# Token lists from products on chip instead of buckets in DRAM, gate-scaled rows, another order on POOL, and expert weights rounded by ACT

## What was changed

- **Lists without DRAM.** `buckets`, its clearing, the scatters and the gather of names go. `places` also finds for each token how many whole 128s its rank has (`line`) and the rest (`spot`). `mark_spots` (DVE) makes for each 128 tokens a 128x128 table with a one at the token's spot (tiles 0 to 2 in blocks 0 to 2 of the last tile, 3 and 4 behind its last block, 5 behind its places). `slots` makes each token's slot and, in three rounds of eight columns, `parts`: in the slot's column the token's number, in two parts. `lists` (PE) adds up 24 products of the tables with `parts`, and DVE adds both halves to `ids`.
- **Rank products** take fp32r operands (`picked`, `upper`, `ones`).
- **Earlier choice, later turns.** Logits in block 2, `choose` in 3, `ranks` in 4, gates and places in 5, turns in 7 to 10, the store at SP's block 12. After the last tile two of the four turns come behind the ranks.
- **Scaled rows.** ACT multiplies the turned rows by the gate; the result in the expert slots is copied without it. (relu(g x W) = g relu(x W) for g > 0.)
- **Experts 0 and 1.** ACT rounds `we_h` from `raw_e`, 16 pieces of 128x768 in the last tile (`expert_hi`); the four POOL loads of it go. POOL's subtractions wait for one piece each. The last raw half is issued two blocks earlier.
- **Row gathers.** Eight with semaphores of their own, then groups of 8, each waited for only when the next has been issued.
- **Block end** with `no_gpsimd_drain=True`.

```diff
-FIRST = 3
+FIRST = 8
 GROUP = 8
+NGROUP = -(-NSLOT // GROUP)
...
-            if f == 6 + B and dt >= 1:
-                store_x1(dt - 1)
+            if f == 12 and dt >= 1:
+                store_x1(dt - 1, x1[:, :, :])
             if t == NCH - 1 and f in (12, 14):
                 expert_raw(0, f // 2 - 6)
-            if t == NCH and f in (6, 11):
-                expert_raw(1, f // 11)
-        store_x1(NCH - 1)
+            if t == NCH and f in (6, 9):
+                expert_raw(1, f // 9)
+        store_x1(NCH - 1, last_x1[:, :, :])
...
         def expert_lo(i):
             e, n, c = i // 8, i // 4 % 2, i % 4
-            if c == 0:
-                pool.wait_ge(raw_in[n], 16 * e + 16)
-                pool.wait_ge(hi_in[e][n], 16)
+            pool.wait_ge(cast_done, i + 1)
             cols = slice(W1 * n + PART * c, W1 * n + PART * (c + 1))
...
-        pool.wait_ge(blank_out, 32)
-        for t in range(NCH - 2):
-            give_names(t)
-        pool.wait_ge(y_out, 32 * NCH)
-        for e in range(2):
-            for n, (w, part) in enumerate(halves):
-                pool.dma_start(we_h[:, e, part], w[e]).then_inc(hi_in[e][n], 16)
         for i in range(2 * WE // PART):
             expert_lo(i)
-        for t in range(NCH - 2, NCH):
-            give_names(t)
-        for p in range(2):
-            pool.wait_ge(given[p], 16 * B * NCH // 2)
-        pool.wait_ge(line_done, 1)
-        pool.indirect_dma_start(out=names.rearrange("n p o -> n (p o)"), out_offset=None, in_=buckets.rearrange("(n p) o -> n (p o)", p=128),
-                                in_offset=bass.IndirectOffsetOnAxis(ap=line_i[0:NS, :], axis=0),
-                                bounds_check=EMPTY, oob_is_err=False).then_inc(names_in, 16)
...
-                act.wait_ge(x1_out, 16 * t + 16)
-            act.activation(x1[:, b, :], AUX[:, 0:DM], ACT.Copy).then_inc(x1_done, 1)
+                act.wait_ge(gate_done, t + 1)
+                if t < NCH - 1:
+                    act.wait_ge(x1_out, 16 * t + 16)
+            act.activation(rows[:, b, :], bank[:, 0:DM], ACT.Copy, scale=gate[:, b:b + 1]).then_inc(x1_done, 1)
...
+        def expert_hi(i):
+            e, n, c = i // 8, i // 4 % 2, i % 4
+            if c == 0:
+                act.wait_ge(raw_in[n], 16 * e + 16)
+            cols = slice(W1 * n + PART * c, W1 * n + PART * (c + 1))
+            act.activation(we_h[:, e, cols], raw_e[:, cols], ACT.Copy).then_inc(cast_done, 1)
...
+                elif 8 <= f < 8 + B:
+                    turned(dt - 1, f - 8)
             if t < NCH:
                 delta_slot(t, 2 * f + 1)
+            if t == NCH and f < 8:
+                expert_hi(f)
+            elif t == NCH and f >= 9:
+                expert_hi(f - 1)
+        expert_hi(15)
...
+            over = steps[:, 1:NCOL].unsqueeze(1).broadcast_to([128, B, NCOL - 1])
             then(dve.tensor_tensor(rank[:, :, :], RK.rearrange("p (b e) -> p b e", b=B),
                                    over_columns(filled[t % 2][:, :]), ALU.add))
-            then(dve.tensor_tensor(rank[:, :, :], rank[:, :, :], chosen[:, :, :], ALU.mult))
+            then(dve.tensor_tensor(filled[(t + 1) % 2][:, :], filled[t % 2][:, :], ADD, ALU.add))
+            then(dve.tensor_tensor(rank[:, :, :], rank[:, :, :], mine, ALU.mult))
             then(dve.tensor_reduce(place[:, :], rank[:, :, :], AX.X, ALU.add))
-            then(dve.tensor_tensor(filled[(t + 1) % 2][:, :], filled[t % 2][:, :], ADD, ALU.add))
-            after(dve, given[t % 2], 16 * B * (t // 2))
-            dve.tensor_copy(place_i[t % 2][:, :], place[:, :]).then_inc(placed, 1)
+            then(dve.tensor_tensor(past[:, :, :], place[:, :].unsqueeze(2).broadcast_to([128, B, NCOL - 1]), over,
+                                   ALU.is_ge))
+            then(dve.tensor_reduce(line[:, cols], past[:, :, :], AX.X, ALU.add))
+            dve.scalar_tensor_tensor(out=spot[:, cols], in0=line[:, cols], scalar=-128.0, in1=place[:, :], op0=ALU.mult,
+                                     op1=ALU.add).then_inc(placed, 1)
...
+        def mark_spots(t):
+            dve.wait_ge(placed, t + 1)
+            n = B * t % (KD * B)
+            dve.tensor_tensor(here[t // KD][:, n:n + B, :], spots[:, :].unsqueeze(1).broadcast_to([128, B, 128]),
+                              spot[:, B * t:B * (t + 1)].unsqueeze(2).broadcast_to([128, B, 128]),
+                              ALU.is_equal).then_inc(here_done, 1)
...
+            then(dve.tensor_tensor(mine, picked[:, :, :].bitcast(F32), begin.unsqueeze(1).broadcast_to([128, NCOL, NE]),
+                                   ALU.mult))
+            then(dve.tensor_reduce(slot[:, :], mine, AX.X, ALU.add))
+            then(dve.tensor_tensor(slot[:, :], slot[:, :], line[:, :], ALU.add))
+            dve.wait_ge(up_done, NF1 * NCH)
+            for n in range(0, NCOL, NLIST):
+                cols = slice(n, n + NLIST)
+                hit = h2[1][:, 0:NLIST * NSLOT].rearrange("p (c s) -> p c s", c=NLIST)
+                then(dve.tensor_tensor(hit, slot[:, cols].unsqueeze(2).broadcast_to([128, NLIST, NSLOT]),
+                                       slot_no[:, :].unsqueeze(1).broadcast_to([128, NLIST, NSLOT]), ALU.is_equal))
+                dve.tensor_scalar(parts[:, cols, 0, :], hit, slot_p[:, :], None, ALU.mult)
+                then(dve.tensor_tensor(parts[:, cols, 1, :], hit,
+                                       first_token[:, cols].unsqueeze(2).broadcast_to([128, NLIST, NSLOT]), ALU.mult))
+                dve.sem_inc(parts_done, 1)
...
+            dve.wait_ge(listed, 1)
+            token = h2[1][:, 0:NSLOT]
+            then(dve.tensor_reduce(token, LIST.rearrange("p (o s) -> p s o", o=2), AX.X, ALU.add))
+            dve.tensor_scalar(ids[:, :], token, float(NT), None, ALU.add).then_inc(routed, 2)
...
-            if dt >= 1 and f == 2 + B:
+            if dt >= 1 and f == 3:
                 choose(dt - 1)
-            if dt >= 1 and f == 4 + B:
+            if dt >= 1 and f == 5:
                 gates(dt - 1)
                 places(dt - 1)
+            if t == NCH and f < KD:
...
+        def lists():
+            pe.wait_ge(here_done, NCH)
+            for c in range(NCOL):
+                if c % NLIST == 0:
+                    pe.wait_ge(parts_done, c // NLIST + 1)
+                t = c // B
+                n = c % (KD * B)
+                last = pe.matmul(LIST, here[t // KD][:, n, :], parts[:, c, :, :].rearrange("p o s -> p (o s)"),
+                                 start=c == 0, stop=c == NCOL - 1)
+            last.then_inc(listed, 1)
...
-            if dt >= 1 and 2 <= f < 2 + B:
-                turn(dt - 1, f - 2)
-                gate_logits(dt - 1, f - 2)
-            if dt >= 1 and f == 3 + B:
+            if dt >= 1 and f == 2:
+                gate_logits(dt - 1)
+            if dt >= 1 and f == 4:
                 ranks(dt - 1)
+            if dt >= 1 and 7 <= f < 7 + B:
+                turn(dt - 1, f - 7)
             if t < NCH:
                 delta_slot(t, 2 * f + 1)
         down(NCH - 1, NF1 - 1)
-        pe.wait_ge(x1T_done, KD * NCH)
-        pe.wait_ge(placed, NCH - 1)
-        for b in range(B):
-            gate_logits(NCH - 1, b)
+        gate_logits(NCH - 1)
         pe.wait_ge(relu_done, NF1 * NCH)
-        for b in range(B):
-            for m in range(KD):
-                last = pe.transpose(turn_bank[b][:, 128 * m:128 * (m + 1)], x1T[:, m, C * b:C * (b + 1)], ident[:, :])
-            last.then_inc(last_turned, 1)
+        for b in range(2):
+            turn(NCH - 1, b, turn_bank[b])
         ranks(NCH - 1)
-        pe.wait_ge(names_in, 16)
-        pe.wait_ge(placed, NCH)
-        for o in range(2):
-            last = pe.transpose(AUX[:, NS * o:NS * (o + 1)], names[:, :, o], ident[0:NS, 0:NS])
-        last.then_inc(names_turned, 1)
+        for b in range(2, B):
+            turn(NCH - 1, b, turn_bank[b])
+        lists()
...
-        pool.wait_ge(routed, 1)
+        pool.wait_ge(routed, 2)
         for s in range(FIRST):
             gather(s, first_rows[s])
-        for first in (FIRST, *range(GROUP - 1, NSLOT, GROUP)):
-            end = first + GROUP - first % GROUP - 1 if first == FIRST else first + GROUP
-            for s in range(first, end):
-                gather(s, gathered)
-            pool.wait_ge(gathered, 16 * (end - FIRST))
+        for g in range(1, NGROUP):
+            for s in range(GROUP * g, min(GROUP * (g + 1), NSLOT)):
+                gather(s, group_in[g % 2])
+            if g > 1:
+                pool.wait_ge(group_in[(g - 1) % 2], 16 * GROUP * (g // 2))
+                pool.sem_inc(gathered, 1)
+        pool.wait_ge(group_in[(NGROUP - 1) % 2], 16 * (GROUP * ((NGROUP - 2) // 2) + NSLOT - GROUP * (NGROUP - 1)))
+        pool.sem_inc(gathered, 1)
...
-        block = ctx.enter_context(nc.Block())
...
+        block = ctx.enter_context(nc.Block(no_gpsimd_drain=True))
```

230 lines of the change are left out of this document (108 added, 122 removed).

## The program it belongs to

```python
k_n = k / (norm(k) + 1e-6)
for t in range(768):                        # 4 x 8 heads, state 48 x 48
    y[t] = q[t] @ state
    state += beta[t] * outer(k_n[t], v[t] - k_n[t] @ state)
x = y as 3072 tokens x 384
x = maximum(x @ w_in, 0)**2 @ w_out         # 384 -> 2048 -> 384
logits = x @ w_gate                         # 8 experts
e = argmax(logits); gate = softmax(logits)[e]
out = gate * (maximum(x @ w1[e], 0) @ w2[e])   # 384 -> 1024 -> 384
```

## Baseline

| | us |
|---|---|
| median of 3 runs | 1056.2 |
| lowest, highest | 1052.95, 1056.57 |
| the profiled execution | 1057.63 |
| its span | 1055.4 |
| PE busy in the span | 911.2 |
| DVE, ACT, POOL busy | 452.9, 423.9, 216.0 |
| mean granted TensorE clock | 0.923 of 2.4 GHz |

### Its profile

The page is one execution under the profiler, slowest core; times in us unless marked ns, Lnnn a source line. Parts: engine busy times, 40 slices in busy tenths (PEclk is TensorE's granted clock), DMA queues, the critical chain, the costliest instruction groups (busy, mean ns, idle before and its releaser), DMA issues. The chain is left out here.

```text
span 1055.4 us, 26075 instructions
## 1 busy us (share of the span) xinstructions
PE 911.2 (86%) x10405; PEld 779.1 (74%) x10406; DVE 452.9 (43%) x927; ACT 423.9 (40%) x737; POOL 216.0 (20%) x164
## 2 busy tenths in 40 slices
PE   3263999999799999999999889917969999899994
PEld 2253787788678887887888678716859899798994
DVE  6979678446634673475222212222113323223220
ACT  4132645753654457436534344302212333223331
POOL 3000000000100010001002052426555523466200
PEclk7575899999989999999999899958979999999998
DMA  7015559734963395348436986254466633452100
GB/s 301 2 33 205 202 182 366 278 122 144 204 232 144 123 266 215 124 153 247 153 111 205 376 317 223 113 150 120 113 245 240 222 143 127 157 202 83 52 14 6
DMA packets 37692, 182.39 MB, mean 173 GB/s; under 512 B 5486, under 2 KB 8852, under 8 KB 31202
## 3 DMA queue, kind: packets, MB, share of 16 engines
q1 hardware_dynamic: 30530, 145.02, 41.0%
q0 software_dynamic: 7072, 36.05, 9.6%
HBM read 154.09 MB, written 28.34 MB: 173 GB/s over the span
## 5 line engine op out<-in xcount | busy, mean ns | idle before, releaser
L727 DVE TENSOR_TENSOR h_l<-h,h_h 128x512 fp32r<-128x512 f32 x96 | 70.7, 737 | 203.9 <-ACT h_h L471 199.5
L463 ACT ACTIVATE relu<-HP 128x512 f32<-128x512 f32 x96 | 57.4, 598 | 220.1 <-PE HP L1087 217.7
L344 POOL DMA_INDIRECT buckets<-token,place_i x24 | 24.0, 999 | 548.4 <-DVE place_i L774 451.0
L1085 PE MATMUL HP<-x_h,ring 128*128 128x512 f32 x288 | 120.4, 418 | 15.2 <-issue 7.0
L1098 PE MATMUL ACC<-h_h,ring 128*128 128x512 f32 x288 | 117.9, 409 | 1.8 <-DVE h_l L727 1.8
L1087 PE MATMUL HP<-x_l,ring 128*128 128x512 f32 x288 | 115.3, 400 | 1.0 <-issue 1.0
L1086 PE MATMUL HP<-x_h,ring 128*128 128x512 f32 x288 | 115.5, 401 | 0.0
L1099 PE MATMUL ACC<-h_h,ring 128*128 128x512 f32 x288 | 113.7, 395 | 0.0
L1100 PE MATMUL ACC<-h_l,ring 128*128 128x512 f32 x288 | 113.1, 393 | 0.0
L1398 PE MATMUL HP<-we_h,xT_h 128*128 x186 | 78.9, 424 | 17.6 <-POOL we_l L1264 13.7
L1264 POOL TENSOR_TENSOR we_l<-raw_e,we_h 128x3072 fp32r<-128x3072 f32 x12 | 81.1, 6777 | 35.1 <-DMA we_h<-in_w 35.1
(11 more groups left out here) (199 smaller groups left out, 1695.3 us busy)
## 6 DMA issues: line engine op xcount, KB each, us to landing
ring<-w_scratch SPq DMA_DIRECT2D x80, 768.0 KB, 5.2
we_h<-in_w POOLq DMA_DIRECT2D x16, 1536.0 KB, 9.9
raw_e<-in_w SPq DMA_DIRECT2D x16, 1536.0 KB, 7.0
w_scratch<-ring SPq DMA_DIRECT2D x16, 768.0 KB, 4.7
kT<-in_kT SPq DMA_DIRECT2D x6, 1024.0 KB, 12.2
kk<-in_k SPq DMA_DIRECT2D x6, 1024.0 KB, 8.5
qT<-in_qT SPq DMA_DIRECT2D x6, 1024.0 KB, 12.7
vv<-in_v SPq DMA_DIRECT2D x6, 768.0 KB, 6.6
```

The costliest lines, as they stand in the source:

```text
L1085: pe.matmul(HP[n % 2][:, :], win_h[:, cols], x_h[:, k, :], start=k == 0, stop=False)
```

## Measured

Run time went down by 3.2%.

| | before | after |
|---|---|---|
| median of the runs, us | 1056.4 (1052.95 to 1057.07, 4 runs) | 1021.6 (1020.45 to 1025.05, 4 runs) |
| ratio after / before | | 0.9683, 95% interval 0.9652 to 0.9714 |
| profiled execution, own time / span | 1057.6 / 1055.4 | 1025.05 / 1023.3 |

The changed kernel is 34.7 us faster by the medians. The prediction said 50.7 us and 1006; the range holds the result, near its upper end. So 16 us of the forecast gain are missing, and most of this text is about where they went. The upper end of the range was made for two of the named rivals at once, and what happened was neither of them, so that the range holds the result is in part luck. The profiled execution of the changed kernel is the slowest of its four, and the two profiles differ by 32.1 us of span, 18.6 less than the sum said.

The account below looks back on a forecast made before the run. PE was busy 86% of the span, so only its idle places could move, five of them. Terms 9 + 8.4 + 4.6 - 1 + 10.3 + 10.9 + 8.5 = 50.7 off 1057.6 gave 1006.9, forecast 1006; range 999 to 1024.

Parts of the forecast that it names:

- two of the named rivals at once: Whole kernel: misses add, so two rivals together give 1023, which set the range's upper end.
- Term 1: Second dense tile: without the bucket scatters the 7.03 us wait and half-speed blocks behind it go, 9 us.
- Term 2: Start of last dense tile: four 1.5 MB high-half loads go, both ring waits vanish, ACT's casts cost 0; 8.4 us.
- the port rule: Last tile: h_l caught behind POOL pieces would lose 8 us over 16 blocks; left out of the sum.
- Term 3: Five dense tiles: one-pass rank products save 4.6 us, moved transposes and logits cost nothing, VectorE allowed -1 us.
- Term 4: Chain between last dense block and expert slots: first row gather at 700.0 instead of 711.29, less 1 charged; 10.3 us.
- The late store of the scaled rows: Chain's end: rival that this store lands last and the first gather still comes late, 1017, chance 0.04.
- Term 5: Row gathers without waits between groups: sixth slot's wait shrinks from 9.60 to 1 to 2, full speed behind; 10.9 us.
- the choking rival: Row gathers: sixteen or more outstanding slow each issue to over 3.1 us, all gains lost, 1063; chance 0.03.
- PE is free at G + 58: Sixth slot: G is the first row gather's start; expert 2 ready at G + 58.9, so PE waits 1 to 2.
- Term 6: Block end: POOL's drain of 8.482 us behind the last scatter goes, 8.5 us.
- the stall stays: Second dense tile: ring loads queue behind keys, queries and rows whatever the scatters do; 1015, chance 0.13.

Follow-up runs that it names:

- warm_lists: Changed kernel with fourteen 512-column products, whose result nobody reads, ahead of the list products: 1019.8 us, ratio 0.9682.
- no_first_scatters: Kernel before with the first tile's four bucket scatters, issued in the second dense tile, left out: 1049.2 us, ratio 0.9933.
- before_no_drain: Kernel before with the block ending without POOL's drain: 1047.8 us, ratio 0.9943.

## Afterwards

### Why the prediction was right and wrong, by its steps

**Term 1, the scatters in the second tile (9).** 6.0 measured. The drop in the DMA rate was the scatters' (340 and 397 GB/s without them). Two steps failed. "Ring loads, which feed PE every block, are caught in it" took a wait marked "issue" for one on the ring; the better reading is a late instruction fetch, with 2 of the 7 us open. And the sum took the whole wait back: a stop of 1.65 us in the small products stays without any scatters, and where half clock follows it costs 1.5. "The four other tiles' scatters stall no product" was true of one trace at most: the fourth tile gained 1.9, and another execution of nearly the same kernel had blocks 3 us longer in two of these tiles.

**Term 2, the four high-half loads (8.4).** 9.5 measured, so size and place were right, and the cause was not. The step that failed is "6.3 MB of the work around it is what goes away". With the bytes back and only the queue ahead of them cleared, no wait came; with the same bytes 12 us later, 5.4 us. I had listed what moves past what on POOL's queue and had not asked when the loads would start if the scatters alone went. The casts cost nothing, as predicted (4.08 between relus beside them), and the loss by the port rule of the Trainium skill ("SBUF — State Buffer", section SBUF: two separate sides) did not show: h_l has a longest time of 0.71 us in the changed kernel against 1.64 before (1.62 in the earlier trace rows). That is no test of the rule, since in the last tile no h_l starts while a POOL piece runs; they miss each other, as the prediction said.

**Term 3, rank products (4.6, VectorE -1).** 0.90 for each block, 4.5: right. No cost on VectorE shows. But "transposes and logits only move to other blocks; their count stays" is the step that lost 16 us. I costed a moved step at nothing because its count stayed. The order has a price twice: 24 narrow products in a row can bring half clock on the wide ones behind them (1.55 where it comes, here in all five tiles), and a turn in the block ahead of ScalarE's copy makes the next turn wait for it (1.75 a tile). The second could have been read from the code: before, the copy stood in the block of its turn, after, one block later, with a relu and two squares ahead of it, and the bank is single. The first could not be read from the dense tiles of before, where no more than six narrow products stand together, but it had a sign in that trace: behind the last dense block the same 24 stand in a row (682.54), and half clock follows them there in all 14 profiles.

```profile
683.00:685.00 2.00, 2.00 (x20) 2.00 (x20) 0.00 (x0) 0.00 (x0) 0.00 (x0) 1.00 0.00 0
685.00:688.00 3.00, 3.00 (x16) 3.00 (x16) 1.67 (x9) 1.54 (x4) 0.00 (x0) 0.50 0.00 0
```

A short idle time of PE (0.69 us) stands ahead of those, so this place alone would not have told the two causes apart.

**Term 4, the chain (10.3).** 8.9. From the first logits to the first gather 19.9 instead of 17.5; the mis-sized term is the list products, 0.22 each at half clock instead of 0.13 (2.1 us back in warm_lists). I had scaled them from the rank products at their own clock and had not asked what clock PE would have there; it is at 0.50 from 679.3 on, since the end of the logits, 11 us ahead of them. Nearly all else of the chain fits: VectorE's rounds end 15.4 us after the first logits, predicted 14.7. The late store of the scaled rows did not happen: it is issued at 686.1, 11 us ahead of the first gather.

**Term 5, the gathers (10.9).** 39.3 us from first to last (predicted 39.1), a landing in 3.0 to 4.3, so the choking rival is out, and expert 2 ready 59.1 after the first gather (predicted 58.9). The gain is 7.5, and 9.4 with the 1.9 up to the last scatter. What failed is "PE is free at G + 58": it was free at G + 53. The 57.0 of the kernel before was the number of one execution, in which two of the first slots were slow (8.72, 10.57, 11.16 and 9.67 us between their starts, with stops of PE marked "issue"). The two other profiles of the old gathers, no_first_scatters and before_no_drain, have 9.6 for these slots, PE free at G + 53.7 and 53.4, and waits of 12.83 and 13.28. Expert 2 comes at G + 66.5 to 66.7 in all three, so the gain of the stage is sound, and the wait left over is the gate at G + 59.1 less the 53. Hence 6.13, with half clock behind it: of the 2.8 that the sum gave back for full clock only 0.6 came (the slot takes 11.82 us, 12.41 before, 9.6 at full clock). The 1.9 are mostly these 0.6 and the pitch of the 25 slots behind, 9.64 before and 9.59 now; ScalarE's copy of the result takes 0.49 and not 0.58 since it no longer scales, and that it sets the pitch was not tested.

**Term 6, the drain (8.5).** 8.6 in both traces, and nothing behind the span; by the runs of the drain alone 6 (3.6 to 8.4).

**Unforeseen:** 1.8 us at the start, 1.7 of them ahead of the first relu. It is no effect of the change: the first relu comes at 108.07 in the profile of the kernel before and at 106.41 in the changed one, but at 104.95 and 105.93 in the two other profiles of the old kernel and at 105.4 to 106.8 in the changed kernel's copies.

Of the rivals, "the stall stays" came true in a fifth of its size (1.5 of 7.5 us); none of them was the one that happened. I had looked for waits and transfers in new places and not for the cost of the same PE work in a new order.

### To carry to other kernels

Cost a moved product by where it lands: narrow products spread between wide ones are cheap, many in a row can slow down the wide ones behind them, and a product and the copy that frees its bank belong in the same step. When a slow transfer leaves an in-order queue, ask when everything behind it will now start; its start time can be worth more than its bytes. A wait marked as issue need not be one on the tile that the next instruction reads. And a difference of one stage between two executions can be chance: look for the same stage in every copy whose edit leaves it alone.

### What the runs showed of the hardware

- 24 products of 8 columns in a row, 2.75 us with PE never idle, were followed by about 3 us at 1.2 GHz (about 7 in two of them) in 28 of 40 tiles. Six at a time with wide ones between, never in 120 groups.
- PE stopped for 1.65 to 4.17 us between two products of a run that has no wait in it, in 13 traces, and went on 1.28 to 1.46 us behind the end of a 16 KB packet of instructions. It stopped for 7.03 us when one such packet took 3.6 us on full DMA engines, against 1.15 on the average, and went on 3.76 behind its end.
- 31 row gathers on POOL's queue without a wait between them went out 1.31 us apart and landed in 3.0 to 4.3 us.
- Fourteen wide products whose result nobody reads, put into a wait, brought the list products behind them from 0.22 to 0.14 us.
